# The dense stage in dense expert order, with scattered outputs

### What is the reference?

```python
out[mask] = gate_w[mask, None] * (h @ w2[e])      # h = relu(x[mask] @ w1[e]), for each expert e
...
h = x @ w_in                                      # dense layer, x of 2304 x 512, w_in of 512 x 2048
g = h - np.tanh(h)
return (g @ w_out).astype(np.float32)             # w_out of 2048 x 512
```

### What does the change do?

In the expert stage VectorE works out for each token its place in the order of the experts without padding. Three numbers per token (row in y_rows, token, gate) are scattered by GpSimd into a table in DRAM, order_rows, with one indirect DMA for each of 18 columns of 128 tokens; SyncE loads the table back into SBUF. The dense stage then takes rows in the order of the table. Its first 256 rows are gathered into the buffer of token rows while the expert tiles still run (they lie in the first ten tiles), and gated by VectorE there. The end of the expert stage no longer waits for the last store of y; ScalarE and GpSimd do so inside the dense stage. All eight loads of w_out are issued from its start, the last three after the first rows have been turned. From the second group on, the gather of the next group is issued after the sums of the third step; the scatter of the group before is issued after the sums of the second step. Each tile of 128 output rows is scattered to out by token, by GpSimd, in place of the direct stores by SyncE.

```diff
@@ -1233,6 +1242,8 @@
             expert = sp.value_load(plan[0:1, FIRST, 0:1], min_val=0, max_val=E - 1)
             for c in range(UP, CHUNKS):
                 sp.dma_start(early_half(rows, c), weight_chunk(w1, w2, expert, c)).then_inc(second_half[c - UP], 16)
+
+            sp.dma_start(token_f[:], token).then_inc(order_step, 16)
 
             def load_set(before, source):
 
@@ -1251,6 +1262,9 @@
                     expert = sp.value_load(plan[0:1, EXPERT, bass.ds(before + 1, 1)], min_val=0, max_val=E - 1)
                     load_set(before, lambda c: (staged(stage, c), weight_chunk(w1, w2, expert, c)))
             load_set(last, dense_source)
+
+            sp.wait_ge(rows_moved, 16 * T)
+            sp.dma_start(order[:], order_dram.rearrange("(t p) c -> p t c", p=P)).then_inc(order_step, 16)
 
...
+            pool.wait_ge(entry_done, 1)
+            for t in range(T):
+                pool.indirect_dma_start(order_dram, bass.IndirectOffsetOnAxis(dense_pos[:, t:t + 1], 0), entry[:, t, :],
+                                        None).then_inc(rows_moved, 16)
             split_set(last, 0)
             for t in range(1, MT):
                 pool.wait_ge(x_in[t], 16)
+
+            pool.wait_ge(order_step, 32)
+            pool.wait_ge(y_stored, 16 * (FIRST_Y + GT))
+            for i in range(GT):
+                pool.indirect_dma_start(rows[:, FIRST_Y + i, :], None, y_dram[0:(FIRST_Y + GT) * P, :], bass.IndirectOffsetOnAxis(
+                    order[:, i, 0:1].bitcast(U32), 0)).then_inc(rows_moved, 16)
+            pool.wait_ge(rows_moved, 16 * (T + GT))
...
             tile(fourth + 3, turn=False, last=True)
-            take_y(fourth + 3)
-
-            act.wait_ge(y_stored, (fourth + 4) * 16)
-            nc.scalar.activation(y_row[:, 0:1], y_row[:, 0:1], ACT.Identity)
+            take_y(fourth + 3, stored=y_last)
 
         @block.vector
         def _(dve):
...
+            def enter():
+                tall = [P, T, E - 1]
+                chain(nc.vector.scalar_tensor_tensor(gaps[:], tiles_of[:, 1:1 + E], P - 1.0, counts[:], ALU.add, ALU.subtract))
+                chain(nc.vector.tensor_copy(slot_f[:], pos_i[:].bitcast(I32)))
+                chain(nc.vector.tensor_tensor(beyond[:], slot_f[:].unsqueeze(2).to_broadcast(tall),
+                                              start[:, 1:E].unsqueeze(1).to_broadcast(tall), ALU.is_ge))
+                chain(nc.vector.tensor_tensor(beyond[:], beyond[:], gaps[:, 0:E - 1].unsqueeze(1).to_broadcast(tall), ALU.mult))
+                chain(nc.vector.tensor_copy(entry[:, :, 0], slot_f[:]))
+                chain(nc.vector.tensor_reduce(norm[:, 0, :], beyond[:], AX.X, ALU.add))
+                chain(nc.vector.tensor_tensor(slot_f[:], slot_f[:], norm[:, 0, :], ALU.subtract))
+                chain(nc.vector.tensor_copy(dense_pos[:], slot_f[:]))
+                dve.wait_ge(order_step, 16)
+                chain(nc.vector.tensor_copy(entry[:, :, 1], token_f[:]))
+                nc.vector.tensor_copy(entry[:, :, 2].bitcast(F32), gate[:]).then_inc(entry_done, 1)
 
...
                     chain(nc.vector.reciprocal(gate[:], norm[:, 2, :]))
+                    enter()
...
+                y = rows[:, FIRST_Y + i, :]
+                nc.vector.tensor_scalar(y, y, order[:, i, 2:3].bitcast(F32), None, ALU.mult)
 
...
         def posts_of(g):
 
             return POSTS * g
...
         def _(sp):
             def load_w(m):
                 rows = w_out.rearrange("(k m p) d -> m p k d", k=2, p=P)[m]
-                sp.dma_start(wo_raw[m][:, 0:4, :].rearrange("p (k h) d -> p k (h d)", k=2), rows).then_inc(wo_in[m], 16)
-
-            load_w(0)
-            load_w(1)
-            sp.wait_ge(gathered[0], 16 * GT)
-            for m in range(2, KP):
+                sp.dma_start(wo_raw[m][:, 0:4, :].rearrange("p (k h) d -> p k (h d)", k=2), rows).then_inc(landed(m)[0], 16)
+
+            for m in range(KP):
+                if m == KP - 3:
+
+                    sp.wait_ge(yt_ready, 2)
                 load_w(m)
-            for g in range(GROUPS - 1):
-                b, j = g * GT // FULL, g * GT % FULL
-
-                if g == 0:
-                    sp.wait_ge(first_out, GT)
-                else:
-                    sp.wait_ge(post_step, posts_of(g))
-                whole = out[b * S:b * S + FULL * P, :].rearrange("(p j) d -> p j d", j=FULL)
-                sp.dma_start(whole[:, j:j + GT, :], o_sb[:]).then_inc(o_stored, 16)
-
-            sp.wait_ge(post_step, posts_of(GROUPS - 1))
-            for b in range(B):
-                rows, t = tail_at(b)
-                sp.dma_start(out[(b + 1) * S - TAIL:(b + 1) * S, :], o_sb[rows, t - (T - GT), :]).then_inc(o_stored, 16)
-            sp.wait_ge(o_stored, 16 * (GROUPS - 1 + B))
...
             def turn_y(g, half):
 
-                pe.wait_ge(gated, GT * (g + 1))
                 if g > 0:
 
+                    pe.wait_ge(gated, GT * g)
                     pe.wait_ge(y_split, 2 * g + half)
                 for c in range(2):
                     at = (2 * half + c) * P
                     for i in range(GT):
-                        op = nc.tensor.transpose(turned(g, half)[:, c, i * P:(i + 1) * P], y_sb[:, i, at:at + P], id_sb[:])
+                        op = nc.tensor.transpose(turned(g, half)[:, c, i * P:(i + 1) * P], (y_sb if g else y_first)[:, i, at:at + P],
+                                                 id_sb[:])
...
                 act.wait_ge(*gathers_of(g))
                 for i in range(GT):
                     t = g * GT + i
-                    nc.scalar.activation(y_sb[:, i, :], y_sb[:, i, :], ACT.Copy, scale=gate[:, t:t + 1]).then_inc(gated, 1)
+                    nc.scalar.activation(y_sb[:, i, :], y_sb[:, i, :], ACT.Copy,
+                                         scale=order[:, t, 2:3].bitcast(F32)).then_inc(gated, 1)
...
-                act.wait_ge(wo_in[m], 16)
+                act.wait_ge(*landed(m))
...
-            act.wait_ge(bias_set, 1)
-            for m in range(EARLY):
-                split_w(m)
-            gate_y(0)
+                    act.wait_ge(o_stored, 16 * GT * g)
+                nc.scalar.activation(o_sb[:, 1, HALF_D:D], m_ps[:, 0, 0, :], ACT.Identity).then_inc(acc_read, 1)
+
             split_y(0, 0)
             split_y(0, 1)
+            act.wait_ge(bias_set, 1)
+
+            act.wait_ge(y_last, 16)
+            split_w(0)
             read_h(0)
+            split_w(1)
             read_h(1)
             split_g(0)
...
@@ -1908,16 +1944,27 @@
         @block.gpsimd
         def _(pool):
             def gather(g):
-                if g > 0:
+                if g > 1:
 
                     pool.wait_ge(yt_ready, 2 * g)
-                if g > 1:
-
-                    pool.wait_ge(o_stored, 16 * (g - 1))
+
+                    pool.wait_ge(o_stored, 16 * GT * (g - 1))
                 for i in range(GT):
                     t = g * GT + i
                     pool.indirect_dma_start(y_sb[:, i, :], None, y_dram, bass.IndirectOffsetOnAxis(
-                        pos_i[:, t:t + 1], 0)).then_inc(gathered[g % 2], 16)
+                        order[:, t, 0:1].bitcast(U32), 0)).then_inc(gathered, 16)
+
+            def scatter(g):
+                if g == 0:
+
+                    pool.wait_ge(acc_read, GT)
+                else:
+
+                    pool.wait_ge(post_step, posts_of(g))
+                for i in range(GT):
+                    t = g * GT + i
+                    pool.indirect_dma_start(out, bass.IndirectOffsetOnAxis(order[:, t, 1:2].bitcast(U32), 0), o_sb[:, i, :],
+                                            None).then_inc(o_stored, 16)
 
             def combine(step):
                 g = g_raw[step % 2]
...
@@ -1942,16 +1989,21 @@
                 nc.gpsimd.tensor_tensor(w[:, T4, :], w[:, W21, :], w[:, T2, :], ALU.subtract).then_inc(wo_sum, 1)
                 nc.gpsimd.tensor_tensor(t1_raw[m][:], w[:, W22, :], w[:, T2, :], ALU.subtract).then_inc(wo_sum, 1)
 
-            gather(0)
-            for m in range(KP):
+            sum_w(0)
+
+            pool.wait_ge(y_last, 16)
+            gather(1)
+            for m in range(1, KP):
                 sum_w(m)
-                if m == 1:
-                    gather(1)
             for step in range(KP, LAST_PAIR):
                 g, m = pair_of(step)
                 combine(step)
-                if m == (1 if g == 1 else 2) and g + 1 < GROUPS:
+                if m == 1:
+                    scatter(g - 1)
+                if m == 2 and g + 1 < GROUPS:
...
@@ -2046,12 +2098,12 @@
 
             nc.vector.memset(bend_bias[:], BEND_BIAS)
             nc.vector.memset(end_bias[:], -TANH_END).then_inc(bias_set, 1)
-            split_w(0)
             split_y(0, 0)
             split_y(0, 1)
-            split_w(1)
+            split_w(0)
             bend_h(0)
             take_g(0)
+            split_w(1)
             bend_h(1)
             split_lo(0)
             take_g(1)
```

(83 more changed lines are left out.)

### What did one profiled run look like?

How to read it: one execution, slowest core, us unless ns; L and a number is a source line. 1 busy time by engine, 2 the same in 40 slices (tenths; PEclk the granted TensorE clock), 3 DMA queues, 4 the chain that set the end, 5 groups by cost and what they waited for, 6 DMA issues and landing times. The chain is left out here.

```text
span 1044.6 us, 20526 instructions
## 1 busy us (share of the span) xinstructions
PE 974.9 (93%) x6840; PEld 900.4 (86%) x6841; DVE 661.6 (63%) x1120; ACT 586.1 (56%) x1148; POOL 639.1 (61%) x515
## 2 busy tenths in 40 slices
PE   3899999999999799999999967999999999999996
PEld 2889899899898678888888747899999999999995
DVE  5677777777776871111111106989888878888785
ACT  2667777777776642222222215877656666665653
POOL 1998878878820059659959119145556556565553
PEclk9899999999999899999999998999999999999999
DMA  8767656566751475414432024010101001010000
GB/s 250 192 193 202 180 154 178 174 162 170 226 173 36 141 232 181 162 61 142 141 104 99 30 71 154 1 41 1 42 1 41 31 12 41 1 42 23 19 22 20
DMA packets 55945, 108.32 MB, mean 104 GB/s; under 512 B 17984, under 2 KB 23616, under 8 KB 53568
## 3 DMA queue, kind: packets, MB, share of 16 engines
q1 hardware_dynamic: 49088, 89.93, 29.2%
q0 software_dynamic: 3440, 11.27, 3.4%
q10 hardware_dynamic: 3344, 6.13, 1.7%
HBM read 61.89 MB, written 17.03 MB: 76 GB/s over the span
## 5 line engine op out<-in xcount | busy, mean ns | idle before, releaser
L1927 POOL TENSOR_TENSOR g_raw<-g_raw 128x128 f32<-128x128 f32 x64 | 70.1, 1095 | 164.3 <-DVE g_raw L1981 164.2
L1736 PE MATMUL hd_ps<-y_hi,w_hi 128*128 128x256 f32 x576 | 162.1, 281 | 1.2 <-DVE y_lo L1997 1.1
L1736 PE MATMUL hd_ps<-y_hi,w_lo 128*128 128x256 f32 x576 | 161.3, 280 | 0.0
L1736 PE MATMUL hd_ps<-y_lo,w_hi 128*128 128x256 f32 x576 | 161.3, 280 | 0.0
L1772 PE MATMUL m_ps<-wo_hi,g_hi 128*128 128x256 f32 x448 | 129.2, 288 | 6.3 <-DVE g_lo L1990 6.2
L1040 DVE TENSOR_REDUCE neg_max<-ps 128x1 f32<-128x576 f32 x144 | 108.1, 751 | 29.6 <-PE ps L586 27.0
L1056 DVE TENSOR_TENSOR pt_lo<-ps,pt_hi 128x512 fp32r<-128x512 f32 x144 | 99.3, 690 | 42.7 <-ACT pt_hi L803 40.9
L1772 PE MATMUL m_ps<-wo_hi,g_lo 128*128 128x256 f32 x448 | 126.2, 282 | 0.0
L1772 PE MATMUL m_ps<-wo_lo,g_hi 128*128 128x256 f32 x448 | 125.9, 281 | 0.0
L803 ACT ACTIVATE pt_hi<-ps 128x512 fp32r<-128x512 f32 x144 | 87.0, 604 | 59.6 <-PE ps L633 58.1
L1840 ACT ACTIVATE g_hi<-g_raw 128x896 fp32r<-128x896 f32 x64 | 61.0, 952 | 96.1 <-POOL g_raw L1932 96.1
(11 more groups left out here) (262 smaller groups left out, 2679.9 us busy)
## 6 DMA issues: line engine op xcount, KB each, us to landing
k_st<-qk_split SPq DMA_DIRECT2D x64, 288.0 KB, 4.8
raw_qk<-in_qk SPq DMA_DIRECT2D x14, 1152.0 KB, 5.2
w_stage<-in_w SPq DMA_DIRECT2D x28, 512.0 KB, 3.7
q_st<-qk_split SPq DMA_DIRECT2D x60, 144.0 KB, 3.4
y_rows<-y_row ACTq DMA_DIRECT2D x20, 256.0 KB, 2.3
raw_v<-in_v SPq DMA_DIRECT2D x32, 128.0 KB, 2.3
w_stage<-in_w_in SPq DMA_DIRECT2D x8, 512.0 KB, 3.7
wo_raw<-in_w_out SPq DMA_DIRECT2D x8, 512.0 KB, 5.5
```

What stands on the lines that cost most here:

```text
L1736: op = nc.tensor.matmul(hd_ps[step % DEPTH][:, k * G:(k + 1) * G], w[:, c, cols], y[r][:, c % 2, :], start=c == 0 and k == 0 and h == 0, s ...
L1927: nc.gpsimd.tensor_tensor(g[:, S1, :], g[:, G21, :], g[:, G22, :], ALU.add).then_inc(sum_step, 1)
```

### How long did it take before?

| | |
|---|---|
| time, median of 3 runs | 1047.83 us (1047.03 to 1048.12) |
| time of the profiled execution | 1046.65 us |
| its span | 1044.6 us |
| PE (TensorE) busy | 974.9 us (93%) |
| DVE (VectorE) busy | 661.6 us (63%) |
| ACT (ScalarE) busy | 586.1 us (56%) |
| POOL (GpSimd) busy | 639.1 us (61%) |
| dense stage | from about 621.7 us to the end of the span |

### What was expected?

It took TensorE's standstill at the hand-over and GpSimd's issues in later groups to decide: 10 us gained, less 5 for scatters, less 1 at the end, about 4 us faster, 1043.8 us, range 1037.5 to 1051.5 us.

### Faster or slower?

About level: a run takes 0.49% more time than it did.

The changed kernel takes 1052.21 us (median of five runs, 1052.02 to 1054.33), against 1047.83 us before. The ratio is 1.0049, with a 95% interval of 1.0038 to 1.0061: slower by half a per cent.

A forecast was written before the change was run, and what follows sets the result against it.

The forecast's parts named there:

- The hand-over: Between expert and dense stage: TensorE's wait of 11.33 us nearly goes, first hidden block ends about 12 us earlier.
- The weights of the output product give back 2 us: Behind the start of the dense stage: loading and splitting w_out there takes back 2 us of the earlier start.
- The scatters push every gather: Dense groups after the first: two indirect scatters on GpSimd delay the next gather, 0.7 us in each of seven, 5 us.
- At the end 1 us: End of the kernel: two scatters of about 1.2 us each replace stores that SyncE starts at once, costing 1 us.
- The table of rows costs nothing: Expert stage: scatters of the table and two early gathers fit GpSimd's 44.85 us of idle time, at no cost.
- The strongest way to the other side: Seven dense groups: each gather waits for the scatter's landing, 2 us or more, 14 us in all, 1053 us; slower 0.27.
- 10 us less 5 less 1: Whole kernel: gain between the stages, less scatters in seven groups, less the end, so about 4 us faster.
- the gain of 10 us: Start of the dense stage: about 12 us earlier first hidden block, with 2 us given back by the output weights.

### Why was the prediction wrong?

The forecast was about 4 us faster, 1043.8 us; the kernel took 1052.21 us against 1047.83 us. The main cause of the slower time is one that the prediction did not have: the new buffers moved TensorE's operands in SBUF, and its matmuls became slower where nothing else had changed. The old kernel, given the new positions by unused buffers and nothing else, took 1052.91 us against 1047.65 us, which is 5.3 us more (ratio 1.0053, 1.0035 to 1.0071). An expert tile went from 12.35 to 12.51 us and a dense group from about 43.7 to 44.15 us, the values of the changed kernel, at the full granted clock in both. With the expert stage's operands pushed on by 128 bytes more, to 512 bytes above their old place, the changed kernel's tiles were at 12.35 us again, the table's work included.

Point by point:

- **The hand-over, forecast as about 12 us off the first hidden block: nearly right, 10.8 us.** From the last expert tile to the first transposes 11.21 us became 1.59 us, and the first hidden block ended 10.8 us earlier behind that tile. The clock came back only in part: it read 0.56 and 0.59 from 628 to 632 us, and the 24 matmuls of that block took 4.23 us from start to start, against 4.90 us before.
- **The weights of the output product give back 2 us: too small; 5.3 us.** The transposes start earlier, but the loads of w_out (the weights of the output product) and GpSimd's sums of them still start with the dense stage. Before, the sums began 4 us ahead of the transposes; now they begin 4 us behind them and run until 40 us behind, where VectorE waits for them and works slower beside them (the same split of g takes 1.21 us beside the sums and 0.69 us later). TensorE stood for 4.10 us at the first product (2.00 us before) and started it at half the clock. The 5.3 us are the loss from the first transposes to ScalarE's first copy of a product in the second group, 104.57 us before and 109.89 us after. With the sums replaced by memsets in both kernels it fell to 1.3 us, so 4.0 us are the sums'; the other 1.3 us stay open. Moving only the one gather that lay between the sums brought nothing (1051.91 us against 1052.21 us).
- **The scatters push every gather, 0.7 us in each of seven groups, 5 us: wrong; nothing.** With direct stores in their place the groups kept their 44.15 us. The two scatters of a group, 2.3 us in all, took the idle time before the combination, and the combination after them ran faster, 2.7 us instead of 3.1 us.
- **At the end 1 us: too small; 2.9 us.** From the last sum to the end of the span it took 4.6 us before, 7.5 us with two scatters, and 3.1 us when the changed kernel stored directly, which as a whole took 1047.12 us, 5.1 us less.
- **The table of rows costs nothing: right but for the first tile.** With the expert stage's operands 512 bytes above their old place the tiles are at 12.35 us with the table's work, except the first, 12.91 us against 12.31 us before.
- **The strongest way to the other side named 1053 us, by gathers that wait for the landing of the scatters: near the time by luck, wrong in its cause.** ScalarE's wait for the gather was 2.59 us after and 2.69 us before.

The step that failed first is in the sum, 10 us less 5 less 1: it has no term for the stages that the change doesn't touch, and so took the duration of their instructions as fixed. That term measured 5.3 us. Second, the gain of 10 us was mis-sized: its 2 us given back were 5.3 us. The 5 us counted for the scatters, which cost nothing there, hid part of this by luck; without them the forecast would have lain 5 us further off. Put together from what was measured, 9.6 us gained, 5.3 us given back behind the hand-over, 2.9 us at the end and 5.3 us by positions make 3.9 us more, where the medians say 4.4 us more. Without the positions the change would have ended slightly ahead, near 1047 us; that is an estimate (1052.2 less 5.3), not a run.

The old trace held a sign of it: the same 24 matmuls of a hidden block took 2.79, 2.73 and 2.81 us in a cycle of three groups, and the three buffers of y_hi and y_lo, which hold the moving operand, are used in just such a cycle. The first twelve of the 24 read one buffer, the last twelve the next. The change moved the first two buffers by 32 bytes and left the third and the weights of these matmuls where they were. In the later groups twelve matmuls took, as a median, 1.38 and 1.37 us from the first two buffers and 1.43 us from the third before; after the change it was 1.42 and 1.42 us from those that moved, and 1.43 us still from the one that didn't. So in the dense stage the position of the moving operand itself counts. Starts of the first and the thirteenth matmul of a block and of the product behind it, from the timeline of TensorE before (third buffer 1.43 us, then first buffer 1.38 us):

```profile
811.34 0.28 PE L1736 MATMUL hd_ps<-y_hi,w_hi 128*128 128x256 f32 x1
...
812.77 0.29 PE L1736 MATMUL hd_ps<-y_hi,w_hi 128*128 128x256 f32 x1
...
814.15 0.28 PE L1772 MATMUL m_ps<-wo_hi,g_hi 128*128 128x256 f32 x1
```

And after (1.44 us, then 1.41 us):

```profile
814.56 0.28 PE L1770 MATMUL hd_ps<-y_hi,w_hi 128*128 128x256 f32 x1
...
816.00 0.28 PE L1770 MATMUL hd_ps<-y_hi,w_hi 128*128 128x256 f32 x1
...
817.41 0.29 PE L1806 MATMUL m_ps<-wo_hi,g_hi 128*128 128x256 f32 x1
```

The Trainium skill, "TensorE: Matmul & The Clock Gate" (section "Step-by-step: what each phase is for"), says that the moving operand and the loaded weights come through two independent read ports of SBUF, so that loading weights takes no bandwidth from a running matmul. That sentence doesn't speak of positions, and it doesn't explain what was measured: tiles of 12.35 or 12.51 us, 24 matmuls of 2.73 or 2.84 us. Which bits of the address count, and what they collide with, stays open: in the dense stage a third position, 32 bytes further on and a multiple of 64 again, gave 2.87 us, slower still. In the expert stage x_hi, h_hi and buffers of other engines moved together, so there it isn't shown which of them counts.

For VectorE beside GpSimd, the Trainium skill, "Advanced Engine Details and Errata" (section "GPSIMD Details"), says that the two share a read and a write interface, with conflicts for VectorE instructions of two SBUF inputs. The trace agrees: the split of g, which reads two operands from SBUF, took 1.21 us beside the sums and 0.69 us later, and 0.67 to 0.69 us throughout with memsets in place of the sums.

### What carries over to other kernels?

When a change adds or moves a buffer in a kernel that is bound by TensorE, time the old kernel with the new layout and nothing else before explaining anything: here its 5.3 us were more than the whole loss of 4.4 us. When a wait is removed in front of a stage, look for what else starts with that stage and had been hidden by the wait; the gain ends where that work begins to bound. A store that is issued at the very end is paid in full, so the last one is worth a cheaper path than the others.

### What was not expected of the hardware?

- The rate of matmuls depends on the position of their operands in SBUF, at the full clock and with no wait: 24 matmuls of 256 columns took 2.73 to 2.88 us in three layouts, with a shift of 32 bytes slower from the buffers that moved and not from the one that didn't, and a tile of the expert stage 12.35 or 12.51 us with its buffers 384 bytes further on.
- Issues of an indirect store took about 1.0 us on GpSimd in the groups, those of a gather up to 1.6 us, and the small work behind them ran faster than before, so 2.3 us of extra work on an engine with 2.1 us of idle time cost nothing.
- Ending the program on two scatters from GpSimd cost 4.4 us more than ending on two direct stores.
